# Attention inside a fused attention and MoE kernel: an earlier turn of one tile, other batch sizes for the normalisation, and an earlier split of one pair's key tails

## The diff under test

Three things are done. (1) In slot 1, the turn of the block begins with both halves of the first tile, and the third bank's blocks follow; `low_thirds` is raised once after them and once after the third bank's low halves, and ScalarE waits for the first of the two. (2) The nine tiles of a pair are normalised in batches of 2, 4, 2 and 1 tiles, where it was 3, 3, 2 and 1; merging the maxima, raising, and inverting the totals go by the same batches. (3) While pair 0 is normalised, GpSimd splits the TAILS of pair 1 ahead of the second batch; for all other pairs it does so behind the second batch, as before.

```diff
--- before.py
+++ after.py
@@ -74,7 +74,7 @@
     lag = slots + 2
     ring = 2 * slots + 1
     rest_blocks = key_tiles // len(rest_slots)
-    batches = ((0, 3), (3, 6), (6, 8), (8, 9))
+    batches = ((0, 2), (2, 6), (6, 8), (8, 9))
 
     with ExitStack() as ctx:
         def sb(name, shape, dt=F32):
@@ -232,7 +232,7 @@
         for at in range(pairs + 2):
             for s in range(slots):
                 if has_third(at, s) and turned_index(at, s) is not None:
-                    low_third_phases += 1
+                    low_third_phases += 2 if s == 1 else 1
                     low_third_count[at, s] = low_third_phases
                 for kind, there in (("kq", has_kq(at, s)), ("rest", has_rest(at, s)), ("x", has_rest_product(at, s))):
                     if there:
@@ -443,8 +443,10 @@
                 normalise(g, 0)
                 if g + 1 < pairs:
                     split_keys(g + 1, 0, KA, 0, main)
+                if g == 0:
+                    split_keys(g + 1, 0, TAILS, main, half)
                 normalise(g, 1)
-                if g + 1 < pairs:
+                if 0 < g < pairs - 1:
                     split_keys(g + 1, 0, TAILS, main, half)
                 normalise(g, 2)
                 if g + 1 < pairs:
@@ -526,7 +528,7 @@
 
                 return nc.tensor.transpose(out, source[rows(u), :], ident[rows(u), rows(u)])
 
-            def turn_phase(i, thirds, third_done, low_third_phase):
+            def turn_phase(i, thirds, third_done, low_third_phase, tile_first):
 
                 pair, j = i // key_tiles, i % key_tiles
                 if j == 0:
@@ -545,16 +547,24 @@
 
                 count = len(thirds)
                 for n in range(len(tiles) + count):
-                    if n < count:
-                        third_half(n, 0)
+                    if tile_first:
+                        third = n - 1 if 1 <= n <= count else None
+                        tile = 0 if n == 0 else n - count
                     else:
-                        if n == count and i > 0:
+                        third = n if n < count else None
+                        tile = n - count
+                    if third is not None:
+                        low_third = third_half(third, 0)
+                        if third == count - 1:
+                            low_third.then_inc(low_thirds, 1)
+                    else:
+                        if tile == 0 and i > 0:
                             pe.wait_ge(t_out[0], i)
-                        low_half = tile_half(n - count, 0)
-                        if n == count and thirds:
-                            low_half.then_inc(low_thirds, 1)
+                        low_half = tile_half(tile, 0)
                     if n < len(tiles):
                         high_half = tile_half(n, 1)
+                        if n == 0 and tile_first:
+                            high_half.then_inc(low_thirds, 1)
                         if n == len(tiles) - 1:
                             high_half.then_inc(t_done[1], 1)
                     else:
@@ -684,7 +694,7 @@
                         multiply_rest(at - 1, at, s)
                     thirds, third_done = third_blocks(at, s, at)
                     if i is not None:
-                        turn_phase(i, thirds, third_done, low_third_count.get((at, s)))
+                        turn_phase(i, thirds, third_done, low_third_count.get((at, s)), s == 1 and bool(thirds))
                     elif thirds:
                         turn_blocks(third_ps, thirds, third_done)
                     if at == 0:
@@ -955,7 +965,7 @@
                     if at < pairs:
                         exponentials(at, s, 0)
                         if s == 1 and at >= 2:
-                            act.wait_ge(low_thirds, low_third_count[at, s])
+                            act.wait_ge(low_thirds, low_third_count[at, s] - 1)
                         exponentials(at, s, 1)
                     if at == 0 and s == 1:
                         act.wait_ge(first_turned, 5)
```

## What the kernel has to compute

```python
# q, k, v: (4, 8, 1152, 64) float32
def _attn_ref(q, k, v):
    B, H, S, D = q.shape
    scale = 1.0 / np.sqrt(D)
    q_pool = q.reshape(B, H, S // 2, 2, D).mean(axis=3)
    scores = scale * np.matmul(q_pool, k.transpose(0, 1, 3, 2))
    scores = scores - np.max(scores, axis=-1, keepdims=True)
    attn = np.exp(scores)
    attn = attn / (np.sum(attn, axis=-1, keepdims=True) + 1e-09)
    return np.matmul(attn, v).astype(np.float32)

def reference(**kwargs):
    ...
    attn_out = _attn_ref(**attn_kwargs)
    x = np.ascontiguousarray(attn_out.transpose(0, 2, 1, 3)).reshape(B * S, H * D)
    x = _moe_ref(x=x, **moe_kwargs)       # 2304 x 512, d_ff 1024
    return _moe2_ref(x=x, **moe2_kwargs)  # 8 experts, d_ff 1024
```

## Baseline

| | |
|---|---|
| time, median of 3 | 1006.46 us (1004.81 to 1007.0) |
| the profiled execution | 1004.82 us, span 1002.8 us |
| TensorE matmul (PE) busy | 981.1 us, 98% |
| VectorE (DVE) busy | 702.4 us, 70% |
| ScalarE (ACT) busy | 611.1 us, 61% |
| GpSimd (POOL) busy | 448.9 us, 45% |
| granted clock, mean | 0.996 |
| chain that ended last, by engine | PE 49%, ACT 1%, DVE 1%, the rest 0% |

### Profiler output for the unedited kernel

How to read it: one execution, slowest core, us unless ns; L and a number is a source line. 1 busy time by engine, 2 the same in 40 slices (tenths; PEclk the granted TensorE clock), 3 DMA queues, 4 the chain that set the end, 5 groups by cost and what they waited for, 6 DMA issues and landing times.

```text
span 1002.8 us, 24575 instructions
## 1 busy us (share of the span) xinstructions
PE 981.1 (98%) x8598; PEld 715.2 (71%) x8598; DVE 702.4 (70%) x1543; ACT 611.1 (61%) x1358; POOL 448.9 (45%) x525
## 2 busy tenths in 40 slices
PE   8899999999999999999999999989999999999997
PEld 5566666666666666557788888877888888888885
DVE  5888888888888889854799998989756324133111
ACT  5788888888888888755733443463855444244221
POOL 4877877777888777632222221161212111111101
PEclk9999999999999999999999999989999999999999
DMA  5544444444444445125000000145766615111100
GB/s 142 132 106 110 110 111 110 108 111 111 114 113 102 108 115 151 26 85 179 22 22 22 22 22 22 63 169 188 260 236 205 222 43 194 51 43 34 44 22 2
DMA packets 102321, 101.59 MB, mean 101 GB/s; under 512 B 50926, under 2 KB 71406, under 8 KB 102064
## 3 DMA queue, kind: packets, MB, share of 16 engines
q1 hardware_dynamic: 96976, 88.07, 30.0%
q0 software_dynamic: 4000, 11.28, 3.5%
q10 hardware_dynamic: 1216, 0.59, 0.2%
HBM read 74.73 MB, written 11.27 MB: 86 GB/s over the span
## 4 chain that ended last, share of the span: by engine, by line
PE 49%; ACT 1%; DVE 1%; issue 0%; DMA 0%; POOL 0%; POOLq 0%; DVEq 0%; ACTq 0%
PE wide_ps L988 10%; PE wide_ps L990 10%; PE wide_ps L989 10%; PE o_ps L990 5%; PE o_ps L988 5%; PE o_ps L989 5%; PE t_ps L1469 2%; PE t_ps L1352 1%; PE wide_ps L1427 1%; DMA x_in<-token_rows,source_rows 0%; PE wide_ps L1487 0%; ACT junk_sq L1884 0%; ACT w_split L1943 0%; DVE x_lo L1743 0%; POOL x_lo L1267 0%
## 5 line engine op out<-in xcount | busy, mean ns | idle before, releaser
L424 POOL TENSOR_SCALAR probs<-probs,shares,recips 128x576 f32<-128x576 f32 x286 | 232.4, 829 | 65.5 <-DVE recips L727 65.5
L886 ACT ACTIVATE probs<-wide_ps,lows 128x576 f32<-128x576 f32 x288 | 211.0, 737 | 57.2 <-DVE lows L701 53.8
L701 DVE TENSOR_REDUCE lows<-wide_ps 128x1 f32<-128x576 f32 x288 | 204.6, 750 | 8.5 <-PE wide_ps L580 4.2
L626 PE MATMUL pv_ps<-pt,values 128*64 128x512 f32 x576 | 155.4, 618 | 0.5 <-DVE pt L734 0.3
L1286 POOL DMA_INDIRECT out<-junk,target_rows x25 | 29.5, 1179 | 253.8 <-ACT junk L2014 253.5
L734 DVE COPY pt<-t_ps 128x512 f32<-128x512 f32 x144 | 99.2, 689 | 45.7 <-PE t_ps L527 42.7
L527 PE MATMUL t_ps<-ident,probs 64*128 64x64 f32 x2304 | 123.8, 227 | 0.2 <-DVE pt L734 0.2
L527 PEld LDWEIGHTS t_ps<-ident,probs 64*128 64x128 f32 x2304 | 104.1, 139 | 22.5 <-issue 17.9
L1837 DVE TENSOR_TENSOR y_lo<-t_ps,y_hi 128x512 fp32r<-128x512 f32 x50 | 32.2, 684 | 92.4 <-ACT y_hi L2007 92.4
L1572 DVE SCALAR_TENSOR_TENSOR junk<-x_rows,emb 128x512 f32<-128x512 f32 x128 | 94.5, 791 | 0.1
L881 ACT COPY pt<-t_ps 128x512 f32<-128x512 f32 x144 | 84.7, 588 | 15.9 <-PE t_ps L527 15.8
(11 more groups left out here) (303 smaller groups left out, 2303.7 us busy)
## 6 DMA issues: line engine op xcount, KB each, us to landing
w_raw_e<-in_moe_w SPq DMA_DIRECT2D x60, 512.0 KB, 5.4
k_raw<-in_k SPq DMA_DIRECT2D x32, 256.0 KB, 2.9
q_raw<-in_q SPq DMA_DIRECT2D x30, 256.0 KB, 4.2
qt_hi<-qx_hi SPq DMA_DIRECT2D x60, 128.0 KB, 2.9
qt_lo<-qx_lo SPq DMA_DIRECT2D x60, 128.0 KB, 2.7
token_rows<-x_rows SPq DMA_DIRECT2D x18, 256.0 KB, 2.0
values<-in_v SPq DMA_DIRECT2D x32, 128.0 KB, 2.7
values<-in_v SPq DMA_DIRECT2D x64, 64.0 KB, 2.7
```

The costliest lines, as they stand in the source:

```text
L424: nc.gpsimd.tensor_scalar(where, where, raises[:, par, s, c:c + 1], recips[:, par, s:s + 1], ALU.mult, ALU.mult).then_inc(norm_done if c e ...
L626: last = nc.tensor.matmul(pv_ps[rows(h), :], values[pair % 2][:, h, j, :], pt[i % 2][:, :, h * main // 2:(h + 1) * main // 2], start=(j == 0),
L701: nc.vector.tensor_reduce(lows[:, g % 2, s, c:c + 1], s_ps[c][:, :, 0:part], AX.XY, ALU.max, negate=True).then_inc(low_done[c], 1)
L886: nc.scalar.activation(two_halves(probs(g, s)[:])[:, :, columns(c)], s_ps[c][:, :, 0:part], ACT.Exp, bias=lows[:, g % 2, s, c:c + 1], scal ...
```

## Measured

Slower: a run takes 2.2% more time than it did.

The changed kernel took 1028.19 us (median, 1027.98 to 1028.68) against 1005.9 us before: ratio 1.0222, 95% interval [1.0205, 1.024]. It is 22.3 us slower, almost twice the 11.5 us that were forecast, and outside the range.

What follows compares the result with a forecast made beforehand. It took TensorE, nearly never idle in the attention, as the bound, with GpSimd counting only where TensorE waits. +14.3 us (late split), -2.8 (slot 1) and zero (pair 1) gave +11.5 us: 1018 us, range 1013 to 1021.5.

Steps and rivals of the forecast that it cites:

- The late split: At slot 0, GpSimd's key tails come two halves (1.61 us) later; TensorE waits 1.0 us a pair, +14.3 us.
- The slot 1 turn: In slot 1, ScalarE's second exponential starts 0.1 to 0.2 us earlier: about -2.8 us in 14 pairs.
- The first pair: Pair 1's 1.38 us wait goes, but the first turn must wait for GpSimd until about 37.8 us; counted zero.

## Afterwards

### Why the prediction was wrong in size, and right in direction

**The main cause.** The changed kernel took 1028.2 us against 1005.9, where 1018 was forecast. The batches of 2, 4, 2 and 1 tiles carry the whole loss: with them as the only change the kernel took 1032.8 us. They make two waits for TensorE, which works on a pair of heads in nine slots, 0 to 8. First, with four tiles in the second batch, GpSimd splits the next pair's key tails about 1 us after TensorE wants them at slot 0. Second, with two tiles in the first batch, VectorE merges that batch's maxima in slot 1 and no longer in slot 2, and there its small subtraction stands beside GpSimd's sum of queries and copy of keys: it took 1.53 us where it takes 0.16 at its shortest, and TensorE's slots 2 and 3 grew by 0.68 us. A pair went from 26.14 to 27.70 us.

**The step that failed: the sum left out that the batch size also moves the merge.** The prediction held that GpSimd counts only where TensorE waits for it, at slot 0, and priced its four tiles; it said nothing of VectorE, whose merge, by the same table of batches, moved one slot ahead to where GpSimd holds it. With that merge one slot later the kernel took 1016.3 us, inside the forecast range. Leaving out only the subtraction and keeping every other step in slot 1 gave 1014.9 us, and leaving VectorE as in the changed kernel, but putting GpSimd's sum of queries behind its key split, gave 1016.6 us. So the hold is worth 12 to 13 us, somewhat more than the 10 us by which the forecast fell short. The trace of the kernel before could have warned: it has the sum of queries (374.77 us, 1.28 us long) and the copy of keys (375.99, 0.68) in the place to which the merge moved, just ahead of the old one (377.73).

**The late split: right.** The prediction took 1.0 us a pair, 14.3 us in all. With the first batch merged and inverted in slots 2 and 3 again, as in the kernel before, and everything else as in the change, the kernel took 1016.3 us and a pair 26.81 us; with only the new turn order it took 1001.8 us and 25.85 us. The difference is 0.96 us a pair, and 14.5 us in all, which includes what the first pair lost.

**The slot 1 turn: right.** Forecast was a gain of 2.8 us. Alone it gave 3.4 us (1001.8 us against 1005.2), 0.29 us a pair.

**The first pair: nearly right.** The prediction counted zero: the early split of pair 1's tails takes a wait of 1.38 us away, but fourteen half tiles still have to be normalised ahead of the first turn. In the changed kernel TensorE indeed waited 1.98 us there and began the first turn at 37.75 us, where it had begun at 37.23: half a us lost and nothing gained. With the old batches there is a gain, if a small one. The early split alone took 0.8 us off the median, which is not clear of noise (ratio 0.9992, interval up to 1.0001); with the new turn order as well, TensorE began pair 2 at 55.28 us, against 55.93 with the new turn order alone.

**The two waits don't add up.** With the late split alone taken away (tails split ahead of the batch's fourth tile), the kernel took 1029.7 us: the subtraction was then held 2.48 us and a pair stayed at 27.70. With the subtraction's wait alone taken away it took 1016.3 us, with both away 1002.8 us. What fits all of these is one loop through GpSimd (keys turned in slot 5, split, fourteen half tiles and the key tails, sum, copy, then VectorE, then slot 5 again): it sets the pair's length as long as VectorE is held at its end, and a wait that is taken off it shows up at the next place where it is tied.

### What to carry to other kernels

When a table of batches or stages is shared by several engines, price its change on each of them; here a moved subtraction of 4 numbers a partition cost 12 us, nearly as much as 1.6 us of moved normalising in each pair. When taking away a wait gains nothing, compare the period of the steady state: here it stayed at 27.70 us to the hundredth, which pointed to another tie of the same loop. Parts of a mixed change are worth timing alone: here the new turn order and the early tails with the old batches took 999.9 us, faster than both kernels.

### What the runs showed of the hardware

A VectorE subtraction with both operands in SBUF waits for GpSimd, and can wait for more than one of its instructions. It took 0.16 us at its shortest, and of the 64 in the changed kernel all 45 that took over 0.3 us ended within 0.04 us of the end of a GpSimd instruction. Examples: at 368.72 us with the copy of keys (368.69), held 1.53 us; at 378.18 us with the subtraction of keys (378.16); and, when GpSimd's sum of queries was moved behind the key split, after 0.29 us, with the copy (251.29 and 251.28). The Trainium skill, "SBUF — State Buffer", section "Who interferes with whom", says that a VectorE instruction with two SBUF inputs contends with a GpSimd instruction that reads SBUF, and that the later one is blocked until the first ends. The trace agrees that it is blocked, and by which kind of operands: the reduction to `low`, with one SBUF input, began at 366.99 us in the middle of the sum of queries and took 0.16 us, and none of the 48 such reductions that began while GpSimd worked took longer. It differs on how long: with the tails split earlier the subtraction was issued at 286.92 us, in the last 0.6 us of a normalising run that ended at 287.53 us, and was held on through the whole sum of queries (287.49 to 288.77) and the copy of keys, 2.48 us. Elsewhere it got in behind the instruction that ran, though GpSimd's next one followed as closely: behind the subtraction of keys (the next began at 378.11 us, the end was at 378.16), and between two of the normalising instructions that run from 354.99 us (`below` took 0.39 us at 357.04). Why it got in there and not ahead of or behind the sum of queries stays open.

The granted clock of TensorE fell to half, from 2.4 to 1.2 GHz, for 3.41 us at 38.7 us of the changed kernel, 0.95 us after the end of a wait of 1.98 us; the kernel before has no such step in its attention. With the batches as the only change it fell for 6.83 us at 32.59 us, during a wait of 2.98 us. In the kernel with the tails split inside the batch it also fell for 3.41 us each in pairs 9 and 14, where the longest wait of TensorE was 0.8 us, and these took 29.17 and 29.45 us; its other pairs from 3 to 13 took 27.7, and pair 14 of the changed kernel, which has no step, 28.09. Three kernels had a wait of 1.98 to 2.02 us at the first turn and no step (the one with the later merge, the one without the subtraction, the one with the later sum), so the wait alone doesn't decide it. In the changed kernel the step is a small part of the loss: pair 1 took 27.69 us with it, and 27.08 in the kernel with the later merge, which also lacks the hold.
